# Large loads issued as two transfers: 120 rows and the last 8

## What was changed

A helper issues a large load as two transfers, 120 of 128 rows (105 of 112) and then the last 8 (7). Each raises the semaphore by 16, so every wait on such a load counts 32 per load. It is used for k and decay, q, all parts of v, w3 from its third piece on, w_in, w_out and wc. Unchanged are the first pieces of w3 and w_out2 (`load_piece`), masks, identity, alpha, the first rows of v and k, the moves inside SBUF, the stores and the loads of what the kernel stored itself.

```diff
+LOADED = 32
 ...
+            def load(dst, src, landed):
+                most = src.shape[0] // 16 * 15
+                sp.dma_start(dst[0:most], src[0:most]).then_inc(landed, 16)
+                sp.dma_start(dst[most:], src[most:]).then_inc(landed, 16)
 ...
-                sp.dma_start(kb_sb[0:ROWS, :, :].rearrange("p a b -> p (a b)"), kb[u]).then_inc(s_kb, 16)
+                load(kb_sb[0:ROWS, :, :].rearrange("p a b -> p (a b)"), kb[u], s_kb)
 ...
-                sp.dma_start(qb[u % 2][0:ROWS, :], q[u]).then_inc(s_q[u % 2], 16)
+                load(qb[u % 2][0:ROWS, :], q[u], s_q[u % 2])
 ...
-                sp.dma_start(vs_flat[:, 0:VLOW * VCOLS], vset[u][:, 0:VLOW * VCOLS]).then_inc(s_vlow, 16)
+                load(vs_flat[:, 0:VLOW * VCOLS], vset[u][:, 0:VLOW * VCOLS], s_vlow)
 ...
-            sp.wait_ge(s_vlow, 16)
+            sp.wait_ge(s_vlow, LOADED)
             load_kb(1)
```

More of the change, by code:

```diff
@@ L231, in in_stage @@
         def in_stage(n):
-            return (1, 16 * n) if n else (0, 16)
+            return (1, LOADED * n) if n else (0, LOADED)
         def out_stage(n):
-            return (0, 16 * (n + 2)) if n < OUT_CHUNKS - 1 else (1, 16 * OUT_CHUNKS)
+            return (0, LOADED * (n + 2)) if n < OUT_CHUNKS - 1 else (1, LOADED * OUT_CHUNKS)
         def halves(l, tile, side):
@@ L317, in k_update_waits @@
             if l == 0 and u == 0:
-                eng.wait_ge(s_k0, 16)
+                eng.wait_ge(s_k0, LOADED)
                 return
             if l == 0:
-                eng.wait_ge(s_kb, 16 * (u + 1))
+                eng.wait_ge(s_kb, LOADED * (u + 1))
             eng.wait_ge(s_ku, LEVELS * u + l)
@@ L332, in q_update_waits @@
             if l == 0:
-                eng.wait_ge(s_q[u % 2], 16 * (u // 2 + 1))
+                eng.wait_ge(s_q[u % 2], LOADED * (u // 2 + 1))
             if u or l:
@@ L365, in load_v_high @@
                     sp.wait_ge(s_pv, LEVELS * u)
-                sp.dma_start(vs_flat[:, VLOW * VCOLS:], vset[u][:, VLOW * VCOLS:]).then_inc(s_vhigh, 16)
+                load(vs_flat[:, VLOW * VCOLS:], vset[u][:, VLOW * VCOLS:], s_vhigh)
             def load_v_rows(u):
@@ L370, in load_v_rows @@
                     sp.wait_ge(s_ktv, 2 * u)
-                sp.dma_start(vs[:, :, :, :].rearrange("p h c d -> p (h c d)"), vnat[u]).then_inc(s_vrow, 16)
+                load(vs[:, :, :, :].rearrange("p h c d -> p (h c d)"), vnat[u], s_vrow)
             def load_first(b):
@@ L380, in load_w3 @@
                     sp.wait_ge(s_wp, m - RING + 1)
-                sp.dma_start(w3_sb[m % RING][:, :, :].rearrange("p k m -> p (k m)"), w3t[m]).then_inc(s_w3[m % RING], 16)
+                load(w3_sb[m % RING][:, :, :].rearrange("p k m -> p (k m)"), w3t[m], s_w3[m % RING])
             def load_w_in(n):
@@ L386, in load_w_in @@
                 r = in_stage(n)[0]
-                sp.dma_start(stage[r][:, :], w_in[n]).then_inc(s_stage[r], 16)
+                load(stage[r][:, :], w_in[n], s_stage[r])
             def load_w_out(n):
@@ L394, in load_w_out @@
                 r = out_stage(n)[0]
-                sp.dma_start(stage[r][:, 0:OUT_STEP], w_out[n]).then_inc(s_stage[r], 16)
+                load(stage[r][:, 0:OUT_STEP], w_out[n], s_stage[r])
             def load_wc(n):
@@ L401, in load_wc @@
                     sp.wait_ge(s_wclo, n - 1)
-                sp.dma_start(stage[n % 2][:, 0:WC], wc[n]).then_inc(s_stage[n % 2], 16)
+                load(stage[n % 2][:, 0:WC], wc[n], s_stage[n % 2])
             def store_wp(m):
@@ L449, in load_piece @@
                   .then_inc(s_first_w[n], 16)
-            sp.dma_start(kb_sb[0:ROWS, 0, :], kb[0, :, 0:WIDTH]).then_inc(s_k0, 16)
+            load(kb_sb[0:ROWS, 0, :], kb[0, :, 0:WIDTH], s_k0)
             load_q(0)
-            sp.dma_start(kb_sb[0:ROWS, 1, :], kb[0, :, WIDTH:2 * WIDTH]).then_inc(s_kb, 16)
+            load(kb_sb[0:ROWS, 1, :], kb[0, :, WIDTH:2 * WIDTH], s_kb)
             load_piece(0)
             load_piece(1)
-            sp.wait_ge(s_k0, 16)
+            sp.wait_ge(s_k0, LOADED)
             sp.dma_start(masks_sb[:, :, :].rearrange("p a b -> p (a b)"), masks).then_inc(s_masks, 16)
             load_v_low(0)
-            sp.wait_ge(s_kb, 16)
+            sp.wait_ge(s_kb, LOADED)
             load_piece(2)
@@ L471, in sp_program @@
             load_v_high(0)
-            sp.wait_ge(s_kb, 32)
+            sp.wait_ge(s_kb, 2 * LOADED)
             load_q(1)
@@ L475, in sp_program @@
             load_v_rows(0)
-            sp.wait_ge(s_vhigh, 16)
+            sp.wait_ge(s_vhigh, LOADED)
             load_w3(2)
-            sp.wait_ge(s_q[1], 16)
+            sp.wait_ge(s_q[1], LOADED)
             load_w_in(0)
-            sp.wait_ge(s_vrow, 16)
+            sp.wait_ge(s_vrow, LOADED)
             load_v_low(1)
-            sp.wait_ge(s_w3[2], 16)
+            sp.wait_ge(s_w3[2], LOADED)
             load_w3(3)
             store_wp(0)
-            sp.wait_ge(s_stage[0], 16)
+            sp.wait_ge(s_stage[0], LOADED)
             load_w_in(1)
             store_wp(1)
-            sp.wait_ge(s_vlow, 32)
+            sp.wait_ge(s_vlow, 2 * LOADED)
             load_w3(4)
-            sp.wait_ge(s_w3[0], 16)
+            sp.wait_ge(s_w3[0], LOADED)
             load_v_high(1)
             load_v_rows(1)
-            sp.wait_ge(s_vhigh, 32)
+            sp.wait_ge(s_vhigh, 2 * LOADED)
             load_kb(2)
@@ L499, in sp_program @@
             load_w3(5)
-            sp.wait_ge(s_q[0], 32)
+            sp.wait_ge(s_q[0], 2 * LOADED)
             load_w_in(2)
@@ L511, in sp_program @@
             load_v_rows(2)
-            sp.wait_ge(s_vhigh, 48)
+            sp.wait_ge(s_vhigh, 3 * LOADED)
             load_w_out(1)
@@ L589, in score_product @@
             if l == 0:
-                pe.wait_ge(s_q[u % 2], 16 * (u // 2 + 1))
+                pe.wait_ge(s_q[u % 2], LOADED * (u // 2 + 1))
                 if u:
-                    pe.wait_ge(s_kb, 16 * (u + 1))
+                    pe.wait_ge(s_kb, LOADED * (u + 1))
                     pe.wait_ge(s_st, state_steps(u))
                 else:
-                    pe.wait_ge(s_k0, 16)
+                    pe.wait_ge(s_k0, LOADED)
             else:
@@ L618, in scores_v @@
             if l == 0:
-                pe.wait_ge(s_vlow, 16 * (u + 1))
+                pe.wait_ge(s_vlow, LOADED * (u + 1))
                 if u:
@@ L624, in scores_v @@
             if l == VLOW:
-                pe.wait_ge(s_vhigh, 16 * (u + 1))
+                pe.wait_ge(s_vhigh, LOADED * (u + 1))
             pe.wait_ge(s_mask, LEVELS * u + l + 1)
@@ L649, in k_v_product @@
             if c == 0:
-                pe.wait_ge(s_vrow, 16 * (u + 1))
+                pe.wait_ge(s_vrow, LOADED * (u + 1))
                 pe.wait_ge(s_kt, 2 * u + 2)
@@ L726, in w3_product @@
                 elif kk == 0:
-                    pe.wait_ge(s_w3[m % RING], 16 * ((m - 2) // RING + 1))
+                    pe.wait_ge(s_w3[m % RING], LOADED * ((m - 2) // RING + 1))
                     pe.wait_ge(s_wpc, m - 1)
@@ L869, in q_right @@
             if l == 0:
-                dve.wait_ge(s_kb, 16 * (u + 1))
+                dve.wait_ge(s_kb, LOADED * (u + 1))
             else:
@@ L1036, in k_left @@
             elif u == 0:
-                pool.wait_ge(s_kb, 16)
+                pool.wait_ge(s_kb, LOADED)
             src, dst = k_views(l, 0)
@@ L1196, in split_wc @@
             def split_wc(n):
-                act.wait_ge(s_stage[n % 2], 16 * ((IN_CHUNKS + OUT_CHUNKS) // 2 + n // 2 + 1))
+                act.wait_ge(s_stage[n % 2], LOADED * ((IN_CHUNKS + OUT_CHUNKS) // 2 + n // 2 + 1))
                 if n == 0:
```

## The program it belongs to

```python
def reference(q, k, v, alpha, moe, moe2):      # q, k, v, alpha: 4 x 8 x 768 x 48
    for t in range(768):
        state = alpha[t][:, None] * state + outer(k[t], v[t])
        y[t] = q[t] @ state
    x = y as 3072 tokens x 384
    h = x @ w_in                               # 384 x 2048
    x = (maximum(h, 0) + a * minimum(h, 0)) @ w_out
    h = (x @ w1) * (x @ w2) @ w3               # 384 x 1024, 1024 x 1024
    return h @ w_out2                          # 1024 x 384
```

## The kernel as it stood

| | |
|---|---|
| median of three runs | 869.9 us (869.86 to 871.65) |
| time of the profiled execution | 869.27 us |
| span of the profiled execution | 867.3 us |
| granted TensorE clock, mean over the span | 0.998 |
| TensorE matmuls busy | 855.3 us (99%) |
| VectorE, ScalarE, GpSimd busy | 398.4, 288.0, 278.6 us |
| packets of the SyncE queue | 28000, 69.56 MB, 25.3% of 16 engines |
| share of the chain that ended last | PE 94%, DMA 3%, SyncE 1%, ScalarE 1% |

### Profiler output for the unedited kernel

One profiled execution on the slowest core, in us unless ns is written; L12 is line 12 of the kernel. 1 busy time (PEld: TensorE's weight loads), 2 busy tenths in 40 slices (PEclk: granted clock), 3 DMA queues, 4 the chain that ended last, 5 costly groups with the idle time before them and its releaser, 6 DMA issues.

```text
span 867.3 us, 22081 instructions
## 1 busy us (share of the span) xinstructions
PE 855.3 (99%) x9460; PEld 693.6 (80%) x9460; DVE 398.4 (46%) x584; ACT 288.0 (33%) x515; POOL 278.6 (32%) x272
## 2 busy tenths in 40 slices
PE   8999999999999999999999999999999999999998
PEld 6566888888888888888888888888888888888886
DVE  3454888555555556565555456423222222323221
ACT  3444454343434243434333234222222222222212
POOL 5442756555554545464644224300000000000000
PEclk9999999999999999999999999999999999999999
DMA  8883444242214221413210043020201001020000
GB/s 258 280 280 125 163 140 129 85 143 75 85 33 156 61 84 59 143 43 96 70 56 3 5 128 121 8 73 2 73 1 36 37 14 60 0 73 1 37 1 36
DMA packets 28096, 70.97 MB, mean 82 GB/s; under 512 B 4144, under 2 KB 9456, under 8 KB 26768
## 3 DMA queue, kind: packets, MB, share of 16 engines
q1 hardware_dynamic: 28000, 69.56, 25.3%
HBM read 57.36 MB, written 11.01 MB: 79 GB/s over the span
## 4 chain that ended last, share of the span: by engine, by line
PE 94%; DMA 3%; SPq 1%; ACT 1%; issue 1%; DVE 0%; ACTq 0%
PE bank L297 15%; PE bank L298 15%; PE bank L299 15%; PE more_score_banks L297 8%; PE more_score_banks L298 8%; PE more_score_banks L299 8%; PE score_banks L613 4%; PE score_banks L297 4%; PE score_banks L298 4%; PE score_banks L299 4%; PE bank L632 4%; PE bank L729 3%; PE bank L677 1%; PE score_banks L657 1%; PE score_banks L644 1%; DMA v_sets_sb<-v_sets 1%
## 5 line engine op out<-in xcount | busy, mean ns | idle before, releaser
L1092 POOL TENSOR_TENSOR g_lo<-g,g_hi 128x512 fp32r<-128x512 f32 x96 | 128.3, 1336 | 200.0 <-ACT g_hi L1221 199.7
L1221 ACT CAST g_hi<-g 128x512 fp32r<-128x512 f32 x96 | 59.7, 622 | 299.0 <-DVE g L979 299.0
L977 DVE TENSOR_SCALAR g<-bank,alpha_sb 128x512 f32<-128x512 f32 x96 | 72.0, 750 | 178.1 <-PE bank L299 178.0
L1021 DVE TENSOR_TENSOR ab<-a_sb,bank 128x512 f32<-128x512 f32 x48 | 33.0, 688 | 186.3 <-PE bank L299 126.3
L297 PE MATMUL bank<-x_hi,w_in_hi 128*128 128x512 f32 x288 | 112.8, 392 | 0.3 <-ACT wp_stage L1211 0.3
L298 PE MATMUL bank<-x_lo,w_in_hi 128*128 128x512 f32 x288 | 112.2, 390 | 0.0
L299 PE MATMUL bank<-x_hi,w_in_lo 128*128 128x512 f32 x288 | 112.0, 389 | 0.0
L1040 POOL TENSOR_TENSOR k_decayed<-k_decayed,products 112x512 f32<-112x512 f32 x60 | 74.8, 1247 | 73.1 <-PE score_banks L613 57.7
L297 PE MATMUL more_score_banks<-g_hi,w_out_hi 128*128 128x512 f32 x192 | 80.2, 418 | 0.0
L298 PE MATMUL more_score_banks<-g_lo,w_out_hi 128*128 128x512 f32 x192 | 75.3, 392 | 0.0
L299 PE MATMUL more_score_banks<-g_hi,w_out_lo 128*128 128x512 f32 x192 | 74.9, 390 | 0.0
(11 more groups left out here) (108 smaller groups left out, 1581.2 us busy)
## 6 DMA issues: line engine op xcount, KB each, us to landing
k_and_decay<-k_and_decay_columns SPq DMA_DIRECT2D x11, 896.0 KB, 6.2
v_sets_sb<-v_sets SPq DMA_DIRECT2D x12, 768.0 KB, 5.1
q<-q_columns SPq DMA_DIRECT2D x12, 448.0 KB, 5.7
v_sets_sb<-v_sets SPq DMA_DIRECT2D x12, 384.0 KB, 4.2
v_rows_sb<-v_rows SPq DMA_DIRECT2D x12, 384.0 KB, 3.6
first_mlp_out<-x_out SPq DMA_DIRECT2D x18, 256.0 KB, 2.4
x_lo<-first_mlp_out SPq DMA_DIRECT2D x6, 768.0 KB, 4.7
out<-out_sb SPq DMA_DIRECT2D x18, 256.0 KB, 2.2
```

Source lines behind the costliest of these rows:

```text
L977: dve.tensor_scalar(t, h_bank[:, :], 0.0, alpha_sb[:, f:f + 1], ALU.min, ALU.mult).then_inc(s_neg, 1)
L1021: dve.tensor_tensor(ab[f % 2][:, :], a_sb[f % 2][:, :], b_bank[f % 2], ALU.mult).then_inc(s_ab, 1)
L1092: pool.tensor_tensor(g_lo[n % RING][:, :], g[n % 2][:, :], g_hi[n % RING][:, :].bitcast(F32), ALU.subtract).then_inc(s_glo, 1)
L1221: act.copy(g_hi[n % RING][:, :], g[n % 2][:, :]).then_inc(s_ghi, 1)
```

## Measured

New time over old: 1.0101, so slower.

Six runs of the changed kernel have a median of 879.36 us (875.49 to 880.49), and six of the kernel before one of 869.88 us (867.59 to 874.06). The ratio is 1.0101, with a 95% interval of [1.0074, 1.0127]: 9.5 us slower.

A forecast was written before the change was run, and what follows sets the result against it. TensorE was taken to bound the kernel after about 90 us, transfers the chain up to 31.2 us. A fuller engine (1.6 us) and second issues (1.2 us) sum to 2.8 us, 2.3 us after slack: 872.2 us, range 868.5 to 876.5 us.

The forecast's parts named there:

- The change moves no bytes away; it takes 16 equal parts apart into 15 of the same size and a tail: Large loads, first 90 us: same bytes, parts still 8 or 7 rows plus a tail of 8 or 7 rows.
- The fuller engine: Early loads: the fullest DMA engine gets up to 9 rows instead of 8, at most 3.2 us, about 1.6 us expected.
- SyncE's second issue: Before 18 us and before the moves at 70 us: some three extra issues of 0.33 to 0.44 us, about 1.2 us.
- the chain: Waits on transfers up to 31.2 us: four landings of 7.00, 5.49, 8.12 and 5.25 us, 25.9 us in all.
- Part of it disappears in slack: First 90 us: TensorE fills waits with the product of two weight matrices, so 2.8 us becomes 2.3 us.
- The way to a faster kernel: Crowded 66 us: tails free one lagging engine, landings some 10% earlier, 2.6 us, about 867.5 us; chance of faster by over 0.2%: 0.18.
- Nothing behind 90 us: After about 90 us: TensorE bounds the kernel and DMA has room, so later loads and the last stages cost nothing.

## Looking back

### Why the prediction was wrong

The prediction was 872.2 us, in a range of 868.5 to 876.5 us. The direction was right, and the size was not: it took 879.4 us, a loss of 9.5 us instead of 2.3 us, outside the range.

**The main cause.** Cutting the loads by rows made their packets slower: in the crowded first 66 us the DMA engines were as busy as before (0.90, before 0.88) and moved 237 GB/s instead of 274. Cutting by rows alone costs most of it. With an even cut of 112 + 16 rows (96 + 16 of 112) the kernel took 876.3 us, 1.0075 [1.0055, 1.0094] times the kernel before. Its packets show that the work was shared by all 16 engines: 1456 more, all of them small, which is 91 loads x 16 engines. The data packets stayed the same in number, and yet all packets together took 13% more engine time. With the same loads cut into two halves by columns the kernel took 870.5 us, 1.0006 [0.9991, 1.0021], and the packets 1% more time. So neither the number of issues, nor that of transfers, nor the longer semaphore count is the cause, but that the cut goes through the rows.

**The step that failed: "The change moves no bytes away; it takes 16 equal parts apart into 15 of the same size and a tail".** The sum counted rows on the fullest engine and took the time of a row as given. That step had no term for packets that get slower when the rows are cut. The measured term is 0.0075 of 869.9 us, 6.5 us of the 9.5 us, the largest of all.

**The fuller engine, 1.6 to 3.2 us.** This was the price of an engine that holds a row of the tail beside its part of the main piece. That unevenness costs time is shown: with 104 + 24 rows, about twice the unevenness, the kernel took 886.0 us (1.0195 [1.0178, 1.0212]), clear of the even cut by 9.7 us. Its size in the change itself is less sure. The changed cut takes 879.4 us and the even cut 876.3 us, 3 us apart; the ratio of the two ratios gives 2.3 us, but their intervals overlap. The prediction had put the whole of it into the beginning, and there it could not be placed: with the uneven cut only in the loads up to the first MLP the kernel took 878.6 us, with it only in the later loads 878.0 us. So the size agrees, but that may be luck. The count of packets shows the uneven shares: from 28000 to 28612, 612 more. With one completion packet for each engine of each transfer, 25 loads on 15 + 7 engines instead of 16 and 66 loads on 15 + 8 give 25 x 6 + 66 x 7 = 612. That agrees with the Trainium skill, "DMA: Bandwidth & Descriptors", section "Why a DMA increments its semaphore by 16 and not by 1": a transfer uses the largest number of engines up to 16 that divides its outer size. The page adds that these are the lowest-numbered ones. No profile here names the engines, but the further loss of the more uneven cut is what would follow.

**SyncE's second issue, 1.2 us: not there.** The prediction added three second issues of 0.33 to 0.44 us to the chain. With a second transfer of one element issued behind each whole load, the issue took about 0.6 us and the kernel 870.1 us (1.0004 [0.9992, 1.0016]). SyncE has room between its waits even in the beginning. The prediction had added the issue to the chain without seeing whether the wait behind it would have ended just as late.

**"Part of it disappears in slack": the opposite happened.** The prediction applied its excess to four landings of the chain of waits, 25.9 us in all, and then took 0.5 us off, since TensorE had filler matmuls to take in between. But with the DMA engines about 0.9 busy for 66 us, a slower rate met nearly all the bytes of the stage, and not only the links that the chain passed. 18.1 MB at 237 GB/s instead of 274 is 10 us by this estimate, and the first MLP began 10.5 us later. At the 228 GB/s of the cut of 104 + 24 rows it is 13.3 us, and 13.7 us were measured; at the 253 GB/s of the even cut it is 5.5 against 7.2 us. The estimate fails where only the loads of 112 rows are cut, with 1.5 against 4.2 us: there most of the loss came after the 66 us, as the moves inside SBUF behind a cut load landed in 6.29 us instead of 2.82 us. The filler did not hide the loss. It came late itself: one idle stretch ahead of it grew from 0.67 to 2.46 us. That it, too, waited for loads is likely but not shown, as the profile does not name what ended this stretch.

**The clock is not the main cause.** The granted clock over the first 66 us fell from 0.97 to 0.92, and after that idle stretch eleven matmuls took 5.40 instead of 3.71 us at its lower level. But the kernel with a cut by columns had 0.95 and was not slower, and with the even cut up to the first MLP and the uneven one behind it the clock was 0.97 as before, while the first MLP began 7.9 us late. How much of the 9.5 us the lower clock added in the changed kernel was not isolated.

**The way to a faster kernel did not occur.** The prediction's rival was one engine that runs behind the others and that the tails would relieve (869.9 - 2.6 = 867.3 us, where it says about 867.5). The whole interval of the ratio is above 1, and no cut of these loads was faster.

**Nothing behind 90 us: right.** From the first matmul of the first MLP to the end it was 787.6 us before and 788.2 us after. The later loads got slower as well (with the even cut a DMA share of 0.45 for 119 GB/s from 110 to 220 us, before 0.36 for 109), but TensorE was busy for 110.00 of 110.00 us in both.

**What stays open.** Why a packet of a transfer cut by rows is slower was not isolated. A reason that would fit, and that no run here shows, is which engine gets which rows. The Trainium skill, "DMA: Bandwidth & Descriptors", section "The descriptor swizzle", says that a transfer of 128 rows is shared out so that each engine writes to one port of SBUF of its own. A cut by columns would keep this and was free; a cut by rows could break it. But the loads of 112 rows lost as much as those of 128 when cut (1.0044 in both runs). And the cut by columns was into halves, the cut by rows into 7/8 and 1/8 with a single row per engine in the tail, so the runs differ in this as well. A cut into 64 + 64 rows, or into 7/8 and 1/8 of the columns, was not tried.

### What to carry to other kernels

Where the DMA engines are about 0.9 busy over a stage, take a change of rate on all of the stage's bytes (here 18.1 MB, 10 us), and not only on the transfers that the chain names. Leave large loads whole over all their rows, or cut them by columns into halves, which cost nothing measurable here. Every cut by rows that was tried cost 3.8 to 17 us, and the most uneven one (104 + 24 rows) clearly the most. An additional issue on a queue that waits anyway may be free: look at what ends the wait behind it.

### What the runs showed of the hardware

- The share of busy DMA engines does not tell the rate. Over the first 66 us an even cut by rows was at a share of 0.94 with 253 GB/s, whole loads at 0.88 with 274, a cut by columns at 0.89 with 274.
- The same data packets can take longer. The even cut by rows added 1456 packets under 512 B and no others, and the packets' time rose from 3511 to 3977 us of engine time, 13%.
- 91 additional transfers of 16 rows of 64 bytes each, shared by all engines, moved the time by a ratio of 1.0013 [0.9998, 1.0027]. The packets of the queue rose from 28000 to 30912, which is 91 x 32 and fits one of data and one of completion on each of 16 engines.
- A cut by columns into halves raised the packets from 28000 to 40704, by 45%. The rate stayed at 274 GB/s, and the time moved by a ratio of 1.0006 [0.9991, 1.0021].
